# Constant products on TensorE in the gaps ahead of two expert layers

### What is the reference?

```python
def _attn_ref(x, f_logit, lower_bound):
    ...
    for t in range(S):
        h = f[:, t] * h + i[:, t] * x[:, t]
        y[:, t] = h

def _moe_ref(x, w_gate, w1, w2):          # capacity N // E per expert, best logits first
    ...
    for e in range(E):
        mask = assigned == e
        h = np.maximum(x[mask] @ w1[e], 0.0)
        out[mask] = h @ w2[e]

def _moe2_ref(x, w_gate, w_output_gate, w1, w2):
    ...
    for e in range(E):
        mask = e_idx == e
        h = np.maximum(x[mask] @ w1[e], 0.0)
        ye = h @ w2[e]
        out[mask] = gate_w[mask, None] * eom[mask, e, None] * ye
```

### What does the change do?

A helper issues a number of products of constants, 256 columns wide, into the PSUM bank `h_ps[0]`, whose contents nobody reads. It is called with 26 ahead of the first layer's first transposes, with 12 behind them, with 88 ahead of the second layer's first transposes (and ahead of the wait for its lists), and with 12 behind them. These products wait for nothing and signal nothing.

```diff
@@ -1003,9 +1003,16 @@
             def weights_in(n, ws):
                 apart(pe, s_split, n * PIECES + PIECES)
 
+            def idle_work(n):
+                for _ in range(n):
+                    nc.tensor.matmul(h_ps[0][:, 0:D], ones_bf[:], worse_bf[:, 0:D // E, :].rearrange("p t e -> p (t e)"),
+                                     start=True, stop=True)
+
             for m in (m1, m2):
                 pe.sem_inc(m["z"], NB)
+            idle_work(26)
             turn_rows(m1, 0)
+            idle_work(12)
             moe_loops(pe, 1, first, weights_in)
             pe.wait_ge(m1["xlo"], BLOCKS1 + 1)
             turn_z(BLOCKS1)
@@ -1027,8 +1034,10 @@
                                      start=True, stop=True).then_inc(m2["z"], 1)
                     pe.sem_inc(s_free, 1)
 
+            idle_work(88)
             pe.wait_ge(s_inv2, 1)
             turn_rows(m2, 0)
+            idle_work(12)
             moe_loops(pe, 2, second, weights_in, halves=True)
```

### Where does the old version spend its time?

One profiled execution on the slowest core, in us unless ns is written; L12 is line 12 of the kernel. 1 busy time (PEld: TensorE's weight loads), 2 busy tenths in 40 slices (PEclk: granted clock), 3 DMA queues, 4 the chain that ended last, 5 costly groups with the idle time before them and its releaser, 6 DMA issues.

```text
span 1373.4 us, 34667 instructions
## 1 busy us (share of the span) xinstructions
PE 1222.9 (89%) x10168; PEld 1202.2 (88%) x10169; DVE 809.4 (59%) x2523; ACT 556.0 (40%) x1378; POOL 426.0 (31%) x511
## 2 busy tenths in 40 slices
PE   6895553889999999999999977899999999999996
PEld 6885442879999999999999967899999999999996
DVE  7997777946666766667676663343433444443332
ACT  3443222035435534444454323354444545544442
POOL 1002000014343343443433432233333433333333
PEclk9996566579999999999999987899999999999998
DMA  8994100001221212131312131213131123211111
GB/s 254 294 293 142 61 0 0 0 24 46 93 88 62 96 46 92 46 107 31 107 42 96 46 100 47 96 48 105 40 108 43 56 85 103 101 46 40 46 46 39
DMA packets 72452, 110.50 MB, mean 80 GB/s; under 512 B 10447, under 2 KB 57298, under 8 KB 72435
## 3 DMA queue, kind: packets, MB, share of 16 engines
q1 hardware_dynamic: 43090, 54.82, 12.0%
q0 software_dynamic: 18624, 44.60, 10.8%
q10 hardware_dynamic: 10720, 10.88, 2.6%
HBM read 78.34 MB, written 33.37 MB: 81 GB/s over the span
## 4 chain that ended last, share of the span: by engine, by line
PE 78%; DVE 10%; issue 7%; DMA 3%; POOL 1%; ACT 1%; DVEq 1%; ACTq 0%; POOLq 0%; SPq 0%
PE wide L957 31%; PE bank L945 26%; PE wide_a L945 9%; PE bank L936 3%; PE bank L922 3%; PE wide_a L974 2%; DVE state L1102 2%; DVE feed L1089 1%; DVE x_in L1149 1%; PE wide_a L967 1%; DMA z_list<-z_i,place_i 1%; DMA z_rows<-z 1%; DVE worse_bf L1142 1%; DVE best L1141 1%; DVE sig L1175 1%
## 5 line engine op out<-in xcount | busy, mean ns | idle before, releaser
L1378 DVE SCALAR_TENSOR_TENSOR h_lo<-bank,h_hi 128x256 fp32r<-128x256 f32 x510 | 207.9, 423 | 383.9 <-ACT h_hi L707 372.7
L957 PE MATMUL wide<-w_hi,h_hi 128*128 128x256 f32 x1304 | 369.1, 283 | 0.0
L957 PE MATMUL wide<-w_lo,h_hi 128*128 128x256 f32 x1304 | 361.7, 277 | 0.0
L957 PE MATMUL wide<-w_hi,h_lo 128*128 128x256 f32 x1304 | 361.6, 277 | 0.0
L945 PE MATMUL bank<-x_hi,w_hi 128*128 128x256 f32 x1020 | 295.0, 289 | 20.1 <-issue 16.7
L945 PE MATMUL bank<-x_hi,w_lo 128*128 128x256 f32 x1020 | 287.4, 282 | 0.0
L945 PE MATMUL bank<-x_lo,w_hi 128*128 128x256 f32 x1020 | 287.2, 282 | 0.0
L707 ACT ACTIVATE h_hi<-bank 128x256 fp32r<-128x256 f32 x510 | 190.8, 383 | 209.5 <-PE bank L945 193.8
L957 PEld LDWEIGHTS wide<-w_hi,h_lo 128*128 128x128 f32 x1304 | 245.8, 189 | 0.0
L957 PEld LDWEIGHTS wide<-w_lo,h_hi 128*128 128x128 f32 x1304 | 245.4, 188 | 0.0
L957 PEld LDWEIGHTS wide<-w_hi,h_hi 128*128 128x128 f32 x1304 | 245.0, 188 | 0.0
(11 more groups left out here) (222 smaller groups left out, 1964.4 us busy)
## 6 DMA issues: line engine op xcount, KB each, us to landing
w_raw<-in_moe_w_dram SPq DMA_DIRECT2D x32, 1024.0 KB, 7.5
z_rows<-z POOLq DMA_DIRECT2D x40, 260.0 KB, 2.8
f_in<-in_f_logit_dram SPq DMA_DIRECT2D x19, 512.0 KB, 5.3
x_in<-in_x_dram SPq DMA_DIRECT2D x19, 512.0 KB, 5.9
y_rows<-y_tok ACTq DMA_DIRECT2D x19, 512.0 KB, 3.7
rows<-z_rows,idx POOLq DMA_INDIRECT x92
out_dram<-o_rows,token_id POOLq DMA_INDIRECT x90, 2.5
rows<-y_rows,idx POOLq DMA_INDIRECT x82
```

Source lines behind the costliest of these rows:

```text
L957: last = nc.tensor.matmul(z_ps[s][:, 0:D], hs[:, k, s * P:(s + 1) * P], w2_of(w, ws, k), start=(k == 0 and n == 0), stop=(k == FC - 1 and ...
L1378: v.scalar_tensor_tensor(out=h_lo[:, k, :], in0=h_ps[k % HB][:, 0:NB * P], scalar=0.0, in1=h_hi[:, k, :].bitcast(F32), op0=ALU.max, op1=AL ...
```

### How fast was the old version?

| | before |
|---|---|
| median of 3 runs | 1374.75 us (1374.24 to 1374.98) |
| the profiled execution's own time | 1375.08 us |
| its span in the profile | 1373.4 us |
| mean granted TensorE clock | 0.924 |
| TensorE products busy | 1222.9 us (89%) |
| VectorE / ScalarE / GpSimd busy | 809.4 / 556.0 / 426.0 us |
| share of TensorE in the chain that ended last | 78% |

### Did it help?

Change in run time: -0.3%.

| | before | after |
|---|---|---|
| median, measured in turn | 1374.41 us (1372.36 to 1376.49, 8 runs) | 1370.12 us (1369.03 to 1374.34, 8 runs) |
| ratio | | 0.997, 95% interval 0.9956 to 0.9984 |
| the profiled execution's own time | 1375.08 us | 1373.62 us |
| its span in the profile | 1373.4 us | 1371.7 us |
| mean granted TensorE clock | 0.924 | 0.932 |

The kernel became 4.3 us faster by the medians. The profiled execution of after is one of its slowest, 3.5 us above its median, so its total says little. What follows reads single stretches, above all the one from the first transposes of a layer to its first product with the second weights (line 957). Such a stretch is not touched by what varies ahead of it: over the eight traces of this document the first transposes began anywhere from 284.99 to 289.04 us.

The account below looks back on a forecast made before the run. TensorE was taken as the bound, at the low clock after waiting for gathered rows. Gains of 2.6 + 2.6 = 5.2 us, rounded down for starts that only partly move, gave 1369.8 us, range 1367.6 to 1372.6 us.

Parts of the forecast that it names:

- 2.6 us for each layer: Start of each layer: gain from products leaving the low clock plus faster transposes, in the first layer less 0.4 us of delay.
- 0.5 us from faster transposes: Ahead of each layer's first products: transposes run at the full clock, gaining 0.5 us (1.12 us before in the first layer).
- Products at the low clock: First products of each layer: 26 and 22 ran low, 0.095 us saved on each, gaining 2.5 and 2.1 us.
- The 26 overrun the gap: First layer's gather gap: 26 at 0.213 us take 5.5 us against 5.2 us, pushing the transposes by up to 0.4 us.
- The 12 between transposes and first product fit their pause: First layer, behind the transposes: the 12 take about 1.4 us at the full clock and fit the 1.5 us gap.
- The moment of the rise: At both layer starts: the clock rises from 1.2 to 2.4 GHz after some 5 us of dense products.
- Behind the starts TensorE is the bound: Rest of both layers: bound by TensorE, so an earlier start should reach the end; 5.2 us in sum.
- The rival: Both layers' gaps: clock not raised, constant products overrun by 0.4, 1.1, 4.9 and 0.7 us; 1381.8 us; chance of slower 0.07.

### Why was the prediction right?

The forecast was 1369.8 us with a range of 1367.6 to 1372.6 us; the median is 1370.12 us. The cause is the one named, the granted TensorE clock at the first products of each layer, and it is shown. With the change the first layer's stretch from transposes to the first product with the second weights went from 11.27 to 8.27 us and the second layer's from 11.23 to 9.17 us, together 5.06 us, with the granted clock at 1.00 over 290 to 300 and 830 to 840 us, where it had been 0.84 and 0.53. With fewer constant products in the same gaps (10 and 40 in place of 26 and 88, none behind the transposes), so that the clock was low when the rows came, the stretches took 11.34 and 11.81 us and the kernel the time of before (ratio 1.0002, interval 0.9991 to 1.0014).

That the sum fits so well is partly luck. The forecast counted 2.6 us for each layer; it was 3.00 and 2.06 us. A delay of 0.4 us that did not come in the first layer and 0.5 us from faster transposes that did not come in the second nearly cancel.

Point by point:

- **Products at the low clock, 2.5 us and 2.1 us of gain: right.** From the first hidden product to the first product with the second weights it was 8.66 and 8.24 us before and 6.11 us in both layers after, so 2.55 and 2.13 us.
- **The 26 overrun the gap by up to 0.4 us in the first layer: wrong.** By the forecast's own numbers it is 0.34 us. The 26 took 4.65 us, not 5.5, because the clock rose while they ran, and TensorE still idled 0.76 us before the rows. This term of the sum was 0, and the first layer gave 3.0 us instead of 2.6. Later traces had 4.64 to 4.79 us for them.
- **0.5 us from faster transposes, in each layer: right in the first, wrong in the second.** In the first layer the first product followed the transposes' start by 2.61 us before and 2.16 us after. In the second it followed by 2.99 us before and 3.06 us after, although the transposes took 0.63 us instead of 1.09. The distance was 3.01 us with no constant products between (transposes 0.63 us), 3.00 us with none in this layer at all (transposes 1.09 us), and 2.99 to 3.13 us over all eight traces. Something that does not run on the granted clock sets it. By the code it is TensorE's own loop set-up, which in the second layer loads block counts into registers; that was argued, and no run took the set-up away. The Trainium skill, "Advanced Engine Details and Errata", section "Clock Domains", says that TensorE's sequencer is not behind the clock gate; by that rule, a set-up of fixed length is what one would see, and the traces agree with some 3.0 us at either clock; they do not show what the 3.0 us consist of.
- **The 12 between transposes and first product fit their pause: right in the forecast's case only.** In the first layer they are not needed: 8.27 us without them. In the second they are, by the one trace without them: with both groups of 12 taken out, the clock was low again at the first product and the stretch took 11.24 us, so that the whole gain of that layer was gone. Even with them the clock fell in two of three traces, already during the transposes (12 products in 2.76 and 2.77 us instead of 1.47), but it was back soon after the first product, so that this cost 0.3 to 0.4 us of the 2.1. The forecast had no such term.
- **The moment of the rise, taken as the same each time: wrong.** The 88 took 11.11, 11.43, 12.05 and 12.47 us in four traces of the same start, so the clock rose at different moments; by the granted clock, 2.8 to 5.6 us after the first of them. The Trainium skill, "TensorE: Matmul & The Clock Gate", section "What's actually happening", calls the transition run-variable, by 0.5 us either way; the traces agree that it varies, and by more, over 2.8 us.
- **Behind the starts TensorE is the bound, so that the gain reaches the end: borne out by the times, not by one trace.** The kernel was compared with the one before twice, which gave 4.3 and 3.5 us by the medians; the stretches of the two traces give 5.1 and 4.8 us (3.0 and 1.8 in the second). The rest of the kernel varies too much to follow the gain through it, and in one place it varies in order. From the first product with the second weights to the routing of the first layer's last block it took 520.8 to 522.8 us (mean 521.7) in the five traces whose first layer started at the full clock, and 520.2 to 521.4 us (mean 520.7) in the three whose first layer started at the low one. In the second half of that layer nearly every block took 13.01 or 13.02 us in the five and 12.97 or 12.98 us in the three, at a granted clock of 1.00 in all. So some 1 us of the first layer's 3.0 us may be lost on the way. Eight traces do not prove it, no run asks why, and the cause is open.

The rival, that the constant products all run at the low clock and make the kernel 1381.8 us, did not occur in any run.

### What carries over to other kernels?

Where TensorE waits several microseconds for data and then starts at half its clock, independent constant products that end just before the data land are worth the low-clock products they replace (here 22 to 26, at 0.095 us each), and are worth nothing when they end so early that the clock has fallen again. Size them so that they end before the data even when the clock rises late, and bridge the next pause too if there is one: here the second layer's gain of 2 us was gone in the trace without the 12 cheap products. Before counting a faster piece as a gain, ask whether what starts behind it waits for that piece or for the engine's own sequencer.

### What did the runs show of the hardware that was not expected?

- A pause of one length can cost the clock in one execution and not in the next. With the second layer's constant products alone, TensorE idled 3.00 us, the clock fell during the four transposes behind the pause, and it was at 1.2 GHz for the 12 that followed. In a trace of the change itself 2.66 us of idleness did the same, and in another 2.87 us did not.
- A bf16 constant product was a little quicker than an fp32r one of as many columns at the full clock: 12 ended 1.47 us after their start, with the latency of the last one. The fp32r products started 0.118 us apart in some stretches and 0.1135 us apart in others, so that 12 with the same latency of 0.28 us would take 1.58 or 1.53 us. What switches between these two paces, at a granted clock of 1.00 throughout, no run shows.
- The kernel's time moved by 7 us and more between executions (before, 1371.35 to 1378.78 us in 22 runs, 1370.78 to 1380.41 us in 23 others), so that 8 to 12 runs leave an interval of plus and minus 0.14%, half of the effect studied here.
